# Rows ahead of x's transposes in every tile, a ring for x with a wider pitch, and the last attention rows at the end of the first tile

### What does this kernel compute?

```python
def reference(q, kv, w_sr, moe, moe2):
    kv_pool = kv.reshape(B, H//4, 4, W//4, 4, C).mean(axis=(2, 4))
    k = v = kv_pool.reshape(B, -1, C) @ w_sr          # B=2, 768 keys, C=128
    a = softmax(q @ k.T / sqrt(C))
    x = (a @ v).reshape(B * 12288, C)
    for params in (moe, moe2):                        # E=8, F=1024
        logits = x @ w_gate
        e = argmax(logits)
        gate = softmax(logits)[e]
        if params is moe2:
            gate = gate * sigmoid(x @ w_output_gate)[e]
        x = gate * (relu(x @ w1[e]) @ w2[e])
    return x
```

### What does the change do?

Three places. In every tile's break `tile_rows` now comes ahead of `turn_x`. In the first tile `turn_rows` of attention's last block moves from the break to the end of the tile, behind the two `down` parts, and on ACT `rows_out` moves behind the fourth `h_high`. The ring `xr` starts 160 bytes later and its slots are 1536 bytes apart in a partition instead of 1056; within a slot the two halves stay 528 bytes apart. At the start six warm matmuls of 256 columns become six of 128 columns, with weights from two places by turns.

```diff
-        xr = sb("xr", [P, 4, SUB, PITCH])
+        sb("pad_xr", [P, 40])
+        xr_slots = sb("xr", [P, 4, 384])
+        xr = xr_slots[:, :, 0:SUB * PITCH].rearrange("p k (s c) -> p k s c", c=PITCH)
...
                     warm_split(6, 16, 0, BLOCK)
-                    warm_split(6, 64, 0, BLOCK)
+                    for weights in (16, 144, 16, 144, 16, 144):
+                        warm_split(1, weights, 0, P)
...
                         turns(i, c)
+                        tile_rows(i, c - 1, n)
                         turn_x(i, c + 1)
-                        if at(i, c, 0):
-                            turn_rows(NIT, -1)
-                        tile_rows(i, c - 1, n)
                         up(i, c, 3, n)
                         down(i, c, 0, n)
                         down(i, c, 1, n)
+                        if at(i, c, 0):
+                            turn_rows(NIT, -1)
...
                         h_high(i, c, 2)
+                        h_high(i, c, 3)
                         if at(i, c, 0):
                             rows_out(NIT, -1)
-                        h_high(i, c, 3)
```

### What does the profiler show before the change?

One profiled execution on the slowest core, in us unless ns is written; L12 is line 12 of the kernel. 1 busy time (PEld: TensorE's weight loads), 2 busy tenths in 40 slices (PEclk: granted clock), 3 DMA queues, 4 the chain that ended last, 5 costly groups with the idle time before them and its releaser, 6 DMA issues. The chain is left out here.

```text
span 1886.8 us, 53907 instructions
## 1 busy us (share of the span) xinstructions
PE 1867.9 (99%) x16010; PEld 1848.3 (98%) x16010; DVE 1334.9 (71%) x3525; ACT 1077.8 (57%) x2333; POOL 738.7 (39%) x821
## 2 busy tenths in 40 slices
PE   8999999999999999999999999999999999999998
PEld 7999999999999999999999999999999999999998
DVE  6777777788878687777777777776655555555555
ACT  4677777777777544444544544544555555555554
POOL 6466653366663332332232332233333333333333
PEclk9999999999999999999999999999999999999999
DMA  8345532155551421111151111151211114241111
GB/s 325 105 151 182 187 131 73 52 187 169 169 173 69 138 76 49 56 53 48 54 181 47 56 53 50 53 189 44 72 46 45 45 45 173 66 152 45 45 45 39
DMA packets 138041, 185.90 MB, mean 99 GB/s; under 512 B 17425, under 2 KB 95380, under 8 KB 134368
## 3 DMA queue, kind: packets, MB, share of 16 engines
q1 hardware_dynamic: 112640, 134.16, 22.1%
q0 software_dynamic: 25312, 50.65, 7.6%
HBM read 98.41 MB, written 87.63 MB: 99 GB/s over the span
## 5 line engine op out<-in xcount | busy, mean ns | idle before, releaser
L1708 DVE SCALAR_TENSOR_TENSOR h_lo<-psum,h_hi 128x512 fp32r<-128x512 f32 x800 | 548.4, 692 | 341.4 <-ACT h_hi L1499 319.4
L1499 ACT ACTIVATE h_hi<-psum 128x512 fp32r<-128x512 f32 x800 | 477.7, 597 | 381.2 <-PE psum L1293 376.7
L406 POOL DMA_INDIRECT y_bucket<-kv_store,place x200 | 194.2, 971 | 446.8 <-DVE place L372 390.2
L988 POOL DMA_INDIRECT out<-rows x200 | 193.9, 970 | 379.9 <-DVE rows L1728 342.4
L1293 PE MATMUL psum<-x_hi,w 128*128 128x256 f32 x1600 | 337.3, 286 | 1.6 <-DMA w<-w_table 1.6
L1293 PE MATMUL psum<-x_hi,w_split 128*128 128x256 f32 x1600 | 331.9, 283 | 1.7 <-DVEq L1789 1.3
L1310 PE MATMUL psum<-h_hi,w 128*128 128x256 f32 x1600 | 311.5, 280 | 0.0
L406 POOL DMA_INDIRECT x_bucket<-rows,place x192 | 190.0, 990 | 295.5 <-DVE place L372 215.4
L1293 PEld LDWEIGHTS psum<-x_hi,w 128*128 128x128 f32 x1600 | 266.5, 189 | 1.8 <-issue 1.7
L1293 PEld LDWEIGHTS psum<-x_hi,w_split 128*128 128x128 f32 x1600 | 264.0, 188 | 2.2 <-issue 1.9
L1598 DVE TENSOR_TENSOR pT_lo<-psum,pT_hi 128x512 fp32r<-128x512 f32 x288 | 199.0, 691 | 92.9 <-ACT pT_hi L1444 85.9
(11 more groups left out here) (175 smaller groups left out, 4246.6 us busy)
## 6 DMA issues: line engine op xcount, KB each, us to landing
w_table<-w_split SPq DMA_DIRECT2D x64, 512.0 KB, 3.8
w_raw<-in_moe_w SPq DMA_DIRECT2D x64, 256.0 KB, 4.4
xr<-x_bucket SPq DMA_DIRECT2D x100, 132.0 KB, 2.5
xr<-y_bucket SPq DMA_DIRECT2D x100, 132.0 KB, 2.6
kv_store<-in_kv SPq DMA_DIRECT2D x24, 512.0 KB, 10.6
q_in<-in_q SPq DMA_DIRECT2D x48, 256.0 KB, 2.7
w<-w_table SPq DMA_DIRECT2D x12, 1024.0 KB, 6.6
w_split<-w_table SPq DMA_DIRECT2D x8, 1024.0 KB, 6.5
```

Of the source, the lines that this page charges most:

```text
L406: nc.gpsimd.indirect_dma_start(r.bucket[:, :], bass.IndirectOffsetOnAxis(r.place[:, g, s:s + 1], 0), r.rows[:, g, s, LG:], None, bounds_ch ...
L988: nc.gpsimd.indirect_dma_start(out[:, :], bass.IndirectOffsetOnAxis(rows[:, g, s, LG + ID:LG + ID + 1].bitcast(I32), 0), rows[:, g, s, LG: ...
L1499: nc.scalar.activation(h_hi[:, p, :], bank[p][:, :], ACT.Relu).then_inc(h_hi_done, 1)
L1708: nc.vector.scalar_tensor_tensor(h_lo[:, p, :], bank[p][:, :], 0.0, h_hi[:, p, :].bitcast(F32), ALU.max, ALU.subtract).then_inc(h_lo_done, 1)
```

### What were the times without the change?

| what | value |
|---|---|
| median of 3 runs | 1890.01 us (1889.77 to 1892.17) |
| the profiled execution: its own time, its span | 1888.64 us, 1886.8 us |
| PE busy | 1867.9 us, 99% of the span |
| DVE, ACT, POOL busy | 1334.9, 1077.8, 738.7 us |
| first expert layer's x loads issued | 617.3 to 1266.8 us |
| second layer's x loads issued | 1272.9 to 1861.9 us |
| x's transposes (line 1277) | x400 records, 273 ns median |
| warm matmuls of line 1093 at the start, the two calls of six | 4.52 us to 6.80 us, then the first keys' matmuls |

### What was expected?

The prediction took TensorE, busy for 99% of the span, to bound the kernel. Its sum was 1890.0 - 3.4 - about 0.4 = 1886.2 us, 8 in 10 between 1883.8 and 1888.8 us.

### Faster or slower?

New time over old: 0.9955, so close to no change.

The kernel after takes 1880.15 us (median of 6 runs, 1877.28 to 1884.18), the kernel before, in the same comparison, 1889.72 us (6 runs, 1886.42 to 1892.17). The ratio is 0.9955 with a 95% interval of 0.9945 to 0.9966: about 8.5 us, or 0.45%, faster (the two medians lie 9.6 us apart). I had forecast 1886.2 us and at best 1883.8 us.

The account below looks back on a forecast made before the run.

Parts of the forecast that it names:

- The wait in the first tile: First tile: turn_rows placed last ends its 1.88 us wait and the slow clock; next up about 3.4 us earlier.
- the ring's new place: x's weight loads, hidden behind matmuls: a few ns a tile, either sign, up to 1 us in 200 tiles.
- the shorter warm-up: Start: frees up to 0.6 us of TensorE, but the keys' arrival sets that stretch: zero, small risk of lower clock.
- about 0.4 us off the sum: In the final sum: about 0.4 us subtracted besides the 3.4 us, not assigned to any place.
- The order in the break: Steady break: same matmuls in another order; x's split some 0.45 us later, low half ready well over 1 us before: zero.
- the strongest way to the other side: x transposes before the fourth up, or sparser warm-up: 20 ns in each of 200 tiles or low clock, 4 us; ends 1890.6 us.

### Why was the prediction wrong?

I forecast 1886.2 us (1883.8 to 1888.8) and the kernel took 1880.15 us. The main cause of the outcome is a part that I had priced at zero: the order of two pieces of work in every tile's break, the rows of the tile before and x's transposes for the next tile. With that order alone the kernel took 1883.8 us against 1888.9 us, a ratio of 0.9966 (0.9954 to 0.9978) or 6.4 us where the whole change gave 8.5 us; in the profiled executions the steady part of the first layer got 6.3 us shorter with the order alone and 6.7 us with the whole change. The measured parts add up to 9.4 us, which the intervals allow.

**The wait in the first tile: the mechanism right, the size in part luck.** I said that turn_rows of attention's last block waits 1.88 us for VectorE, that the matmuls behind it run at half rate, and that moving it to the end of the tile brings 3.4 us. With this move alone the wait is gone, the granted clock in that stretch of the kernel after is 1.00 in place of 0.83, and the kernel took 0.9984 of the time (0.9975 to 0.9993), 3.0 us (1.3 to 4.7). In the profiled execution of the kernel after, the next up came 3.53 us earlier (2.75 us behind x's transposes in place of 6.28 us), and 3.15 us of it were left at the transposes of the tile after. But the slow clock doesn't always follow. Eight kernels have the wait in their profile, one execution of each, and in only four of them did the clock fall behind it, the kernel before among them. Where it fell, x's second and third transposes were 9.9 to 10.4 us apart, where it didn't 8.3 us, and with turn_rows at the end 6.3 to 7.1 us (6.86 us in the kernel after). So the wait is worth some 1.4 us (8.3 less 6.86) and the slow clock, when it comes, another 1.7 us. I had read one execution that had both.

**The ring and the warm-up: right as far as the runs can tell.** I priced the ring's new place at up to 1 us either way and the shorter warm-up at zero, and still took about 0.4 us off the sum without saying for which. Each alone gave 0.9998 (0.9989 to 1.0007), an interval of some 1.7 us to either side, so no run shows that 0.4 us. The change with the old ring gave 0.9955, the same as with the new one.

**The order in the break: the step that failed.** The prediction said that in the steady break the same matmuls run in another order, that x's split comes 0.45 us later but has over 1 us to spare, and priced the reorder at zero. I asked only who waits for whom, and found slack. That part holds: TensorE waits for nobody there, before or after. What changes is the distance from one 256-column matmul to the next. In the kernel before twelve of them take 1.41 us in some tiles and 1.36 us in others (117.5 and 113.3 ns each), at a granted clock of 1.00 in both, and the rate holds from one break to the next, 48 matmuls of up and down. That is 48 x 4.2 ns = 0.20 us a slow tile. Before, 53 of 99 first-layer tiles were slow, in a fixed pattern; with the new order 7 or 8 are (two to four of each count are tiles with a wait). The new order itself costs a little: a pair with both tiles fast took 12.54 us before and takes 12.59 us now, because the rows now stand right behind the ranks in every second break. That is 25 ns a tile, about the 20 ns that I had named as the strongest way to the other side, but in the first layer alone, and the rate gave back more. The mean pair went from 12.74 to 12.59 us, 0.15 us over some 49 pairs, 7 us in the whole; the profiled executions show 6.7 us for that stretch.

**What I could have read.** My own row for a steady stretch, 890 matmuls in 100 us, was a mean over two rates. The timeline of two neighbouring tiles had both: 823.12 - 821.71 = 1.41 us, and one tile on 829.62 - 828.25 = 1.37 us for the same twelve matmuls of the same shape. A difference between two equal tiles that nothing waits in was a sign that something other than waiting sets the rate.

**What picks the rate: partly settled.** In steady tiles it changes only across a break, and nobody waits in there. x's transposes as such need not stand last: with each half of the rows split into 16 and 128 columns, in the old order, 2 of 97 tiles were slow, and in the second layer of the kernel before, whose rows are 128 columns wide, 4 were. It isn't the width of the last fp32 matmul either: with a 128-column matmul added behind x's transposes every second tile was slow, with 96 columns there 5 of 99 were, with 112 every second one. And operand addresses take part: the ring alone turned two slow of four into every second, moving it 64 bytes on made the other tiles slow, moving the operand of an added matmul 64 bytes on did the same, and in the kernel with a 128-column matmul behind the rows the ring made the difference between 2 and 43 slow tiles. So the rate depends on the whole make-up of the break: order, widths and places. A rule that gives it beforehand was not found, nor what in the chip holds the rate; a tie between the weight loads and the matmuls that locks in one of two ways would fit, but was only argued. The runs with an added matmul were executed once each; their patterns hold over some 90 tiles of one execution. That the new order yields the fast rate is shown for both rings, and only for this break.

The Trainium skill (page "TensorE: Matmul & The Clock Gate", section "Back-to-back issue gap") gives 262 cycles for the isolated gap of a warm matmul of 256 columns, an estimate of 109 ns at 2.4 GHz; it says that weight loads change the gap in a stream and has no figure for 256 columns there. This trace, a stream with a weight load ahead of each matmul, shows two distances and neither is that one: 113.3 and 117.5 ns. The measurement decides.

### What carries over to other kernels?

On an engine that never idles, compare the distance between starts of equal instructions in neighbouring tiles before pricing a reorder at zero: here a spread of 4% between equal tiles, at the same granted clock, was worth about 7 us, more than the one wait that the prediction was about. When it is there, try the orders of the small pieces between the long matmul runs, each alone and on the chip, and recheck whenever a buffer in such a break is moved or a width changed, because the neighbours of a good arrangement can be bad ones (2 slow tiles turned into 43 by the place and pitch of one buffer). A single wait in such an engine can cost a slow clock behind it besides its own length: here taking away 1.88 us of waiting gave 3.0 us (1.3 to 4.7). Look into more than one execution before pricing that clock, because it followed the same wait in only four of eight profiled kernels.

### What did the runs show of the hardware that was not expected?

- fp32r matmuls of 256 columns with a new weight load each ran start to start in 113.3 or 117.5 ns (1.36 or 1.41 us for twelve) at a granted clock of 1.00, and kept the one or the other for about 48 matmuls, until the next break with small fp32 matmuls.
- Moving one operand by 64 bytes swapped which tiles were slow (ring with slots 1536 bytes apart: 48 and 47 slow tiles, every second one, in opposite places).
- The four row matmul records of 144 columns, from their first start to the next instruction's, took 0.49 us behind an up and 0.57 us behind the ranks, with x's transposes next; with an up next they took 0.40 us, but then the transposes ahead of them took 0.22 us in place of 0.14 us, and the two together the same (0.62 and 0.63 us).
- TensorE stood still for 1.88 us in the same place of eight profiled kernels. In four the granted clock went to its lower level behind it (2.56 us for twelve matmuls in place of 1.36 or 1.41 us), in four it stayed at 1.00.
- Splitting the two 144-column products of a tile into 16 and 128 columns made a steady pair 13.35 us long where a fast pair took 12.54 us: two added narrow matmuls with their weight loads cost 0.4 us a tile. One added fp32 matmul of 128 columns cost about 0.22 us a tile (a pair of 12.99 us in place of 12.54 us).
